# Attention of batches 1 to 3 in halves of 64 tokens, beside a two-part MLP on one core

### What does this kernel compute?

```python
def _attn_ref(q, k, v, alpha):            # each (4, 8, 768, 48) = batch, head, token, dim
    state = np.zeros((B, H, D, D))
    for t in range(S):
        state = alpha[:, :, t, :, None] * state + np.einsum('bhd,bhe->bhde', k[:, :, t], v[:, :, t])
        y[:, :, t] = np.einsum('bhd,bhde->bhe', q[:, :, t], state)

def _moe_ref(x, w_val, conv_w, w_out):    # x = y as (4, 768, 384)
    gate = sigmoid(causal convolution of x with 5 taps per feature)
    return gate * (x @ w_val) @ w_out

def _moe2_ref(x, w_ch1, w_ch2):           # w_ch1 (384, 1536), w_ch2 (1536, 384)
    u = x + real(fft(fft(x, axis=1), axis=2))
    un = (u - mean(u)) / sqrt(var(u) + 1e-6)
    return u + relu(un @ w_ch1) @ w_ch2
```

### What was edited?

In batches 1 to 3 a chunk is worked as two halves of 64 tokens. Scores are formed only within a half (16 matmuls of 48 by 64 by 64 columns in place of 8 of 48 by 128 by 128 columns). What the first half gives to the second goes through a state in the middle of the chunk. Scores and scaled queries stand in one tile, `asked`, under each other, and values and state in another, `keyed`, so that y is one matmul per part, half and head pair (32 of 64 columns in place of 28 of 128). The chunk sum is taken for each half (16 matmuls of K = 64, M = 64 in place of 16 of K = 128, M = 32), and for the first half of the last chunk too. VectorE masks the halves, adds the middle state and then the carried one; ScalarE moves queries to the other head's rows and copies the middle state beside the values. Keys are turned one visit ahead, and the DMAs of the turning have other pieces: the write has runs of 32 elements, the read back whole rows. Y of chunk c, the sums and the scores of chunk c + 1 stand in one visit of TensorE. Batch 0 keeps whole chunks.

```diff
@@ -28,17 +28,19 @@
 DA, DB = 32, 16
 VW = 2 * DH + DB
 CW = CH + 1
+HC = CH // 2
+KR = HC + DH
 WN = ["wval", "wout", "cos", "nsin", "w1", "w2"]
 TG = 2
 NG = 2 * K // TG
 GW = TG * 128
 WARM = 18
-KEYS_FROM, ROWS_FROM = 1, 1
+HALVES_FROM, ROWS_FROM = 1, 1
 
 
 def attention(b, c, *kinds):
     return [(kind, b, c, 0) for kind in kinds
-            if not (kind in ("sum", "state", "kt", "kx") and c == NCH - 1) and not (kind == "kx" and b < KEYS_FROM)]
+            if not (b < HALVES_FROM and kind in ("sum", "state", "kt") and c == NCH - 1) and not (kind == "blk" and c == 0)]
...
     if 0 < b < B - 1:
-        sch += attention(n, 1, "load", "inv", "scale")
-    sch += [("zsum", b, 0, 0), ("oddrow", b, 0, 0)]
+        sch += attention(n, 1, "load", "inv", "kmul")
+    sch.append(("zsum", b, 0, 0))
+    if 0 < b < B - 1:
+        sch += attention(n, 0, "sum")
+    sch.append(("oddrow", b, 0, 0))
+    if 0 < b < B - 1:
+        sch += attention(n, 0, "state", "mid") + attention(n, 1, "blk")
...
+        sch += attention(n, 0, "kmul", "qmul")
+    sch += [("t", b, 0, 0), ("t", b, 1, 0), ("comb", b, 0, 0), ("zsum", b, 2, 0)]
+    if 0 < b < B - 1:
+        sch += attention(n, 1, "qmul", "kx")
+    return sch
+
+
+FIRST = {"pair": (0, 13), "stat": (5, 19), "scores": 1, "sum": 5, "y": (8, 11, 15, 18, 22, 26),
+         "load": (None, 1, 4, 10, 13, 17, 26), "inv": (None, 2, 5, 10, 13, 17, 28), "kmul": (None, 3, 6, 11, 14, 18, 30),
+         "kx": (0, 4, 7, 11, 14, 18, 31), "qmul": (None, 3, 9, 12, 16, 19, 30), "ux": ((6, 8), (17, 19)),
+         "wlo": ((1, 1, "w1"), (2, 1, "w2"), (6, 2, "w1"), (7, 2, "w2")), "x": (16, 27), "gate": (25, 36),
+         "taps": ((17, 17, 18, 19, 20, 20, 21, 21, 22, 23, 23, 24), (29, 29, 31, 31, 32, 32, 33, 33, 34, 34, 35, 35))}
+LATER = {"pair": (0, 6), "stat": (2, 9), "scores": None, "sum": None, "y": (3, 7, 11, 15, 19, 22),
+         "load": (None, None, 1, 5, 9, 13, 22), "inv": (None, None, 2, 6, 10, 14, 24), "kmul": (None, None, 3, 7, 11, 15, 26),
+         "kx": (None, None, 3, 7, 11, 15, 27), "qmul": (None, None, 4, 8, 12, 16, 26), "ux": ((5, 7), (13, 15)),
          "wlo": (), "x": (12, 24), "gate": (21, 36),
          "taps": ((14, 14, 16, 16, 17, 17, 18, 18, 18, 19, 19, 20), (27, 28, 28, 29, 29, 30, 30, 31, 31, 32, 32, 33))}
...
     if n < B:
-        for c in range(-1, NCH):
-            s = plan["y"][c] if c >= 0 else plan["scores"][0]
-            if s is not None:
-                slots[s] += attention(n, c, "sum", "y", "state") if c >= 0 else []
-                slots[s] += attention(n, c + 1, "scores", "kt", "mask") if c + 1 < NCH else []
+        for kind in ("kmul", "kx", "qmul"):
+            for c, s in enumerate(plan[kind]):
+                if s is not None and (c < NCH or n + 1 < B):
+                    slots[s] += attention(*((n, c) if c < NCH else (n + 1, 0)), kind)
+        if plan["scores"] is not None:
+            slots[plan["scores"]] += attention(n, 0, "scores", "kt", "mask")
+            slots[plan["sum"]] += attention(n, 0, "sum", "state", "mid") + attention(n, 1, "blk", "kt")
+        else:
+            slots[0] += attention(n, 1, "kt")
+        for c, s in enumerate(plan["y"]):
+            slots[s] += attention(n, c, "y")
+            if c + 1 < NCH:
+                slots[s] += attention(n, c + 1, "sum", "scores", "state", "mid", "mask")
+            if c + 2 < NCH:
+                slots[s] += attention(n, c + 2, "blk", "kt")
...
+        z6 = region(8 * NP * HC * 4 + 4 * NP * VW * 4)
+        asked = at("asked", [128, 2, 2, NP, 2, HC], F32, z6)
+        qd = at("qd", [128, 2, NP, CH], F32, z6)
+        scores = at("scores", [128, 2, NP, CH], F32, z6 + 2 * NP * CH * 4)
+        z7 = z6 + 4 * NP * CH * 4
+        keyed = at("keyed", [128, 2, 2, NP, VW], F32, z7)
+        v_in = at("v_in", [128, 2, NP, VW], F32, z7)
+        blocks = at("blocks", [128, 2, NP, 2 * DH], F32, z7 + 2 * NP * VW * 4)
...
+        by_head = evens_odds.rearrange("j e p t -> j e (p t)")[:, :, 0:NP * HC].rearrange("j e (p t) -> j e p t", p=NP)
+        key_sums = evens_odds.rearrange("j e p t -> j e (p t)")[:, :, NP * HC:NP * (HC + DH)].rearrange(
+            "d a (p v) -> d a p v", p=NP)
         sums = ctx.enter_context(nc.psum_tensor("sums", [128, NP, 128], F32))[:, :, :]
...
                     x = KEYS_AT[w]
                     sp.wait_ge(s_kx, x + 1)
-                    sp.dma_start(dram[x], turned[:, :]).then_inc(s_kaway, 16)
-                elif kind == "kt" and b >= KEYS_FROM:
+                    for i in range(4):
+                        sp.dma_start(dram[x].rearrange("j (q a) i -> a j q i", a=4)[i],
+                                     turned[32 * i:32 * i + 32, :].rearrange("j (q i) -> j q i", i=32)).then_inc(s_kaway, 16)
+                elif kind == "kt" and b >= HALVES_FROM:
                     x = KEYS_AT["kx", b, a, 0]
-                    sp.wait_ge(s_kaway, 16 * (x + 1))
-                    sp.wait_ge(s_sum, updates(n) - 1)
-                    for i in range(4):
-                        sp.dma_start(kdT[32 * i:32 * i + 32, :, :, :].rearrange("j a p i -> j a (p i)"),
-                                     quarters(dram[x], i)).then_inc(s_kback, 16)
+                    sp.wait_ge(s_kaway, 64 * (x + 1))
+                    sp.wait_ge(s_sum, summed(n - 1))
+                    sp.dma_start(kdT[:, :, :, :].rearrange("t p a i -> t (p a i)"),
+                                 dram[x].rearrange("j (b q) i -> b j (q i)", b=4)).then_inc(s_kback, 16)
...
+                if kind == "clear":
+                    pool.wait_ge(s_y, NCH)
+                    pool.memset(keyed[:, :, :, :, :], 0.0).then_inc(s_clear, 1)
+                    pool.wait_ge(s_clear, 1)
+                    pool.memset(asked[32:64, :, 1, :, 0, :], 0.0).then_inc(s_clear, 1)
...
+                elif kind == "qmul":
+                    n = b * NCH + a
+                    act.wait_ge(s_clear, 2)
+                    act.wait_ge(s_qd, n + 1)
+                    moved = asked[:, n % 2]
+                    act.activation(moved[64:64 + DH, 0, :, 0, :], moved[0:DH, 0, :, 1, :], ACT.Copy).then_inc(s_dup, 1)
+                    act.activation(moved[0:DH, 1, :, 0, :], moved[64:64 + DH, 1, :, 1, :], ACT.Copy).then_inc(s_dup, 1)
+                elif kind == "mid":
+                    n = b * NCH + a
+                    act.wait_ge(s_mid, late(n) + 1)
+                    act.wait_ge(s_y, n - 1)
+                    for e in range(2):
+                        last = act.activation(keyed[0:DH, a % 2, 1, :, 64 * e:64 * e + DH], middle[64 * e:64 * e + DH, :, :],
+                                              ACT.Copy)
+                    last.then_inc(s_midc, 1)
+                elif kind == "blk":
+                    n = b * NCH + a
+                    act.wait_ge(s_st, updates(n - 1))
+                    act.wait_ge(s_y, n - 1)
+                    for e in range(2):
+                        last = act.activation(keyed[64:64 + DH, a % 2, 0, :, 64 * e:64 * e + DH],
+                                              carried[64 * e:64 * e + DH, :, :], ACT.Copy)
+                    last.then_inc(s_blk, 1)
...
+                elif kind == "kmul":
+                    dve.wait_ge(s_kin[c % 2], keys_loaded(b, c))
+                    dve.wait_ge(s_inv, n + 1)
+                    dve.tensor_tensor(tokens(kd_), k_t[:, :, :], tokens(kd_), ALU.mult).then_inc(s_kd, 1)
+                elif kind == "qmul":
+                    dve.wait_ge(s_in[c % 2], queries_loaded(b, c))
+                    dve.wait_ge(s_y, n - 1)
+                    dve.tensor_tensor(asked[:, n % 2, :, :, 1, :], by_halves(q_t[:, :, :]), by_halves(tokens(lam_)),
+                                      ALU.mult).then_inc(s_qd, 1)
                 elif kind == "kx":
...
+                    if b >= HALVES_FROM:
+                        dve.wait_ge(s_dup, 2 * late(n) + 2)
+                        for half in range(2):
+                            rows = slice(half * HC, (half + 1) * HC)
+                            formed = by_head[rows] if half == 0 else by_head[rows, ::-1]
+                            last = dve.tensor_tensor(asked[rows, n % 2, half, :, :, :], formed.rearrange("j e p t -> j p e t"),
+                                                     mask[rows, rows].unsqueeze(1).unsqueeze(1).broadcast_to([HC, NP, 2, HC]),
+                                                     ALU.mult)
+                        last.then_inc(s_mask, 1)
+                        continue
...
+                elif kind == "state" and b >= HALVES_FROM:
+                    dve.wait_ge(s_sum, summed(n))
+                    dve.wait_ge(s_sc, n + 1)
+                    wait_for(dve, s_midc, late(n))
+                    dve.wait_ge(s_st, updates(n - 1))
+                    before = carried if c > 0 else starts[:, :, 1:1 + DH]
+                    dve.tensor_tensor(middle, key_sums[:, 0], before, ALU.add).then_inc(s_mid, 1)
+                    if c < NCH - 1:
```

(117 more changed lines are left out.)

67 lines of the change are left out of this document (39 added, 28 removed).

### What does the profiler show before the change?

One profiled execution on the slowest core, in us unless ns is written; L12 is line 12 of the kernel. 1 busy time (PEld: TensorE's weight loads), 2 busy tenths in 40 slices (PEclk: granted clock), 3 DMA queues, 4 the chain that ended last, 5 costly groups with the idle time before them and its releaser, 6 DMA issues.

```text
span 546.9 us, 13458 instructions
## 1 busy us (share of the span) xinstructions
PE 539.7 (99%) x5539; PEld 519.1 (95%) x5539; DVE 397.7 (73%) x874; ACT 207.3 (38%) x487; POOL 13.0 (2%) x29
## 2 busy tenths in 40 slices
PE   8999999999999999999999999999999999999997
PEld 7989999899999999999999999999999999999997
DVE  8998889989857786989767486998936484653322
ACT  5555554424352135325262134325334133422221
POOL 0010000000000000000000000000000000000000
DMA  8878111444212010455322001246300000022000
GB/s 267 245 271 302 44 44 55 125 153 129 71 53 75 31 44 24 135 138 172 96 62 68 29 1 45 85 139 189 90 1 30 28 2 1 1 59 78 13 28 30
DMA packets 36301, 47.21 MB, mean 86 GB/s; under 512 B 11632, under 2 KB 25200, under 8 KB 35984
## 3 DMA queue, kind: packets, MB, share of 16 engines
q1 hardware_dynamic: 34080, 40.97, 25.3%
q0 software_dynamic: 1728, 5.11, 2.7%
q10 hardware_dynamic: 432, 0.27, 0.2%
HBM read 35.32 MB, written 11.01 MB: 85 GB/s over the span
## 4 chain that ended last, share of the span: by engine, by line
PE 92%; DVE 5%; issue 1%; ACT 1%; DVEq 0%; POOL 0%; POOLq 0%
PE bank L1083 44%; PE bank L1172 27%; PE evens L1110 4%; PE bank L1157 4%; PE bank L1152 3%; PE bank L1240 2%; PE bank L1203 2%; PE sums L1134 2%; DVE w_lo L1006 1%; PE bank L1179 1%; PE bank L1274 1%; PE bank L1209 1%; PE bank L1284 1%; PE sums L1119 1%; DVE h_lo L1065 0%
## 5 line engine op out<-in xcount | busy, mean ns | idle before, releaser
L1065 DVE SCALAR_TENSOR_TENSOR h_lo<-bank,h_hi 128x256 fp32r<-128x256 f32 x144 | 60.1, 418 | 93.9 <-ACT h_hi L802 89.5
L1083 PE MATMUL bank<-unT_hi,w_hi 128*128 128x256 f32 x432 | 123.3, 285 | 0.9 <-DVE h_lo L1065 0.7
L1083 PE MATMUL bank<-unT_lo,w_hi 128*128 128x256 f32 x432 | 122.2, 283 | 0.0
L802 ACT ACTIVATE h_hi<-bank 128x256 fp32r<-128x256 f32 x144 | 55.0, 382 | 175.3 <-PE bank L1083 175.1
L1083 PE MATMUL bank<-unT_hi,w_lo 128*128 128x256 f32 x432 | 121.4, 281 | 0.0
L1172 PE MATMUL bank<-w_hi,h_hi 128*128 128x384 f32 x288 | 98.8, 343 | 0.0
L1172 PE MATMUL bank<-w_lo,h_hi 128*128 128x384 f32 x288 | 97.6, 339 | 0.0
L1172 PE MATMUL bank<-w_hi,h_lo 128*128 128x384 f32 x288 | 97.3, 338 | 0.0
L1083 PEld LDWEIGHTS bank<-unT_hi,w_hi 128*128 128x128 f32 x432 | 81.2, 188 | 3.3 <-DVE h_lo L1065 1.2
L1083 PEld LDWEIGHTS bank<-unT_hi,w_lo 128*128 128x128 f32 x432 | 81.6, 189 | 0.0
L1083 PEld LDWEIGHTS bank<-unT_lo,w_hi 128*128 128x128 f32 x432 | 81.4, 189 | 0.0
(11 more groups left out here) (187 smaller groups left out, 958.5 us busy)
## 6 DMA issues: line engine op xcount, KB each, us to landing
v_in<-in_v_dram SPq DMA_DIRECT2D x24, 224.0 KB, 3.0
w_raw<-in_w_dram SPq DMA_DIRECT2D x2, 2304.0 KB, 10.6
a_in<-in_alpha_dram SPq DMA_DIRECT2D x44, 96.9 KB, 2.3
q_in<-in_q_dram SPq DMA_DIRECT2D x44, 96.0 KB, 2.2
k_in<-in_k_dram SPq DMA_DIRECT2D x44, 96.0 KB, 2.3
turned_blocks<-turned SPq DMA_DIRECT2D x15, 256.0 KB, 2.3
kdT<-turned_blocks SPq DMA_DIRECT2D x60, 64.0 KB, 2.0
out_dram<-u POOLq DMA_DIRECT2D x18, 192.0 KB, 2.3
```

What stands on the lines that cost most here:

```text
L802: act.activation(h_hi[:, f % HBUF, :], ps[:, 0:GW], ACT.Relu).then_inc(s_hi, 1)
L1065: dve.scalar_tensor_tensor(h_lo[:, f % HBUF, :], ps[:, 0:GW], 0.0, h_hi[:, f % HBUF, :].bitcast(F32), ALU.max, ALU.subtract).then_inc(s_re ...
L1083: last = pe.matmul(ps, l, r, start=(i == 0), stop=(i == len(mms) - 1))
```

### How fast was the old version?

| | |
|---|---|
| median of 3 runs | 548.45 us (548.25 to 548.53) |
| span of the profiled execution | 546.9 us |
| TensorE (PE) busy | 539.7 us, 99% |
| TensorE weight loads (PEld) | 519.1 us, 95% |
| VectorE (DVE) busy | 397.7 us, 73% |
| ScalarE (ACT) busy | 207.3 us, 38% |
| DMA packets | 36301, 47.21 MB |

### What happened to the run time?

Change in run time: +12.6%.

The kernel after takes 616.99 us (median of 4 runs, 616.23 to 621.15) against 548.42 us before: ratio 1.1261, 95% interval 1.1226 to 1.1296. It is 68.6 us slower.

The account below looks back on a forecast made before the run. TensorE, busy 99%, was taken as the bound: 18.5 us from 15 visits plus 1.8 us from first score sets, less 3 x 0.2 us for new sums, net 19.7 us, of which 2.5 us lost, gave 531 us (525 to 543).

Parts of the forecast that it names:

- the gain that was forecast: Attention of batches 1 to 3 on TensorE: net 19.7 us saved, of which 2.5 us expected lost.
- TensorE bounds the kernel, so what a visit loses, the end loses.: Batches 1 to 3: TensorE, busy 99% of the span, visits attention between MLP products without a gap; savings reach the end.
- The gain of a visit: TensorE's attention visits: scores 1.10 to about 0.50 us, y 1.63 to about 1.00; 1.2 us each, 18.5 us over 15.
- 2.5 us lost to more work of VectorE and ScalarE.: Fronts and batch 0's MLP: copies of queries and middle state take back 2.5 us of the 19.7 us net.
- The keys' way is hidden: the write nearer half of 8.3 us, against 9.5 us of slots.: Keys through DRAM: write at most 8.3 us, expected nearer half, hidden behind some 9.5 us of four MLP slots.
- The pieces of 128 bytes: Keys' way through DRAM: 128-byte pieces for 512-byte ones, 2048 packets a chunk, at up to 65 ns a packet.
- The way to the other side: Keys' way: slower small packets make each of 15 visits wait 1.5 to 2 us; 555 us, chance of slower 0.07.
- the rival: The slower outcome, by small packets and waits for keys in 15 visits: 555 us, chance of slower 0.07.

### Why was the prediction wrong?

The prediction was 531 us, 525 to 543, with 0.90 on faster. The kernel took 616.99 us, 12.6% more than before.

The main cause: the change made the keys' way from VectorE's transpose through DRAM to TensorE longer (10.4 to 14.4 us in the visits that waited; with the transfers of the kernel before put back, 6.5 to 12.1 us in those that still waited) and its place in the schedule shorter (four slots of the MLP for five), and TensorE waited for it, 35.6 us in eight waits. With that way taken out of the changed kernel (sums over old keys) it took 582.7 us, 34.3 of the 68.6 us less. The second cause stands beside it: ScalarE's new copies wait in program order for VectorE and hold up the high parts of h, which TensorE's next products need, behind them. With the copies put behind the next high part of h the time without the keys' way fell to 564.5 us, and with VectorE's state steps put forward as well to 559.1 us. The last 10.6 us above before, and the gain that was forecast, were not taken apart by a run. The trace of that last run has TensorE idle for 24.8 us (7.2 before), nearly all of the difference before products that wait for low parts from VectorE.

Point by point:

- "TensorE bounds the kernel, so what a visit loses, the end loses." True of the kernel before (99% busy), and not a property that survives the change. After it TensorE is busy for 90% of the span and idle for 61 us, 35.6 of them before the sums of the keys. This step failed by taking a bound from the old profile for the new kernel.
- The gain of a visit (TensorE's work on one chunk of the attention between products of the MLP), forecast at 1.2 us, was right in kind and a little too large: an undisturbed visit went from 3.10 to 2.13 us, 0.97 us less. Y took 1.04 us (forecast 1.00), the scores 0.59 (0.50), the sums 0.50 (0.37, forecast unchanged). Four quarters of the array do work beside each other: 32 passes of scores in 0.59 us where 16 on two took 1.10. The Trainium skill, "TensorEngine Tiling (Array Packing)", section Available Configurations, lists four tiles for 64 by 64; the trace agrees. Over 15 visits 0.97 us is 14.6 us, and the MLPs of batches 1 and 2 show even in the run of 559.1 us only 3.6 us less of TensorE's busy time each.
- "2.5 us lost to more work of VectorE and ScalarE." This term failed by a factor of four to nine. The amount of work was priced (VectorE's busy time did go from 397.7 to 413.3 us only, ScalarE's from 207.3 to 233.4), and not where it stands. With the keys' way out, moving ScalarE's copies behind the next high part of h, with no work removed, was worth 18.2 us, the state steps 5.5 us; with the keys' way kept, in its old form, the two together were worth 10.1 us.
- "The keys' way is hidden: the write nearer half of 8.3 us, against 9.5 us of slots." This is the step that cost most. The size of the write was about right: 4.2 to 5.7 us from its first issue to the issue of the read. But it alone was set against the slots, and the way is longer than the write: in the eight visits that waited, the keys were there 10.4 to 14.4 us after the transpose began, with up to 2.7 us until SyncE came to the write and 5.4 to 6.1 us from the read's issue to the sums, while TensorE was ready after 6.3 to 10.1 us. The kernel before had already stopped for 0.30 us before the sums in a visit that the prediction read as without a gap. The pieces of 128 bytes were feared at 65 ns a packet; measured with nothing else under way they took 14 ns, 28 us of the sixteen engines together for a chunk, where whole rows took 11. (Only the write came to 128 bytes, from whole rows of 2 KB; the read went from 512 bytes to 2 KB.) What was missed is that four transfers take 2.6 us to issue where one takes 0.4, and that the read became one transfer on four of sixteen engines. With the write as whole rows the kernel took 600.2 us, 16.8 less; with the read as four transfers 598.3 us, 18.7 less; with both as in the kernel before 589.4 us, and 7.0 us of the 35.6 us of waits stayed. With the way as changed and the transpose one slot earlier it took 605.0 us, 12.0 less.
- The Trainium skill, "DMA: Bandwidth & Descriptors", section "Why a DMA increments its semaphore by 16 and not by 1", says that a transfer goes to the largest number of engines, up to 16, that divides the slowest dimension on both sides. By that rule a source whose slowest dimension is the 4 blocks gets 4, and one with 32 rows gets 16. The trace agrees: a share of 0.24 to 0.27 while this read ran alone, 0.55 to 0.57 (with issues still going on) when it was four transfers, and 0.98 in a write of the same 256 KB as one transfer with 128 rows outermost.
- The way to the other side was named with 555 us, by small packets and 15 waits of 1.5 to 2 us. Eight long waits of 2.6 to 6.1 us came, 35.6 us in all, and each had a price the sum had no term for: around each the granted clock fell from 1.00 to 0.50 and stayed down for 3.4 to 6.4 us of work. The same 6091 matmuls were busy for 553.7 us in the changed kernel and for 541.8 us with the keys' way taken out. In direction the rival was right, its reason, slow packets, was not, and a chance of 0.07 was far too small for a way whose two legs had been read at 2.3 and 2.0 us under another shape.

### What carries over to other kernels?

When a change speeds up the bound engine by reshaping its operands, follow the data those operands need through issue, transfer and landing with the new shape. Count the transfers on the issuing queue, and look at the outermost dimension of each access pattern, which here set how many DMA engines took part. A kernel in which every engine walks one schedule in order has as its slack the place of each step, not the idle share of the engine: on ScalarE, busy for 38% of the span, a copy that waits for VectorE holds up everything behind it. And a wait on TensorE is dearer than its length, since here the clock fell with it.

### What was not expected of the hardware?

- One transfer of 128 rows of 2 KB with an outer dimension of 4 had a share of 0.24 to 0.27, that of four of the sixteen DMA engines, and moved 78 to 98 GB/s; the same bytes as four transfers of 32 rows went from issue to use in 3.3 to 3.5 us in eight of the nine visits that waited for them, and not in 5.4 to 6.1. One transfer of the same size with 128 rows outermost reached a share of 0.98 and 377 GB/s.
- Writes to DRAM in runs of 128 bytes (512 packets a transfer) landed in 2.2 us, no later than one of whole 2 KB rows, and still took 2.5 times the engine time for the same bytes: 124 GB/s at a share of 0.82 against 377 GB/s at 0.98. The Trainium skill, "DMA: Bandwidth & Descriptors", Specifications, asks for 512 bytes or more for line rate; the trace agrees.
- Small passes on tiles that work beside each other follow at 16 ns (two passes to a float32 matmul): 64 passes of y in 1.04 us, 32 of the sums in 0.50 us.
- Taking one hold-up away does not give its price back while another is near: the two changes of order were worth 23.6 us without the keys' way through DRAM and 10.1 us with it, in the form that it had before.
